# Attention, experts and channel mixer on one core: weights wait in idle buffers, wo is turned earlier, gates and splits are cut in parts

## What was changed

- The weights `wk` and `wq` of the second expert pair, and `wo`, are loaded during the attention into tiles that are not yet in use (`nat`, `o32`), not behind the splits into `wraw`. The first `wq` is split by ACT and DVE instead of POOL.
- `wo` is turned right behind the attention, through two banks of `ps_t`, instead of in two fills at unit 1. The value projections use `ps_o` first, the score tiles and their softmax are interleaved with them, and the "k" projections leave PSUM through ACT instead of DVE.
- The gates of the second batch are made in two parts, behind units 7 and 8, not in one behind unit 8.
- POOL splits each block of `w_ch1` in two halves, behind two different units; the fills stand at other units. In the last three units the fill comes before the remaining transposes.
- At the start `n_local` is loaded first, and the first scores wait for two tiles' worth of q and k only.

```diff
-FILL = [(-1, 1, "p", (1, "k")), (-1, 1, "p", (1, "q")), (0, 1, "p", (1, "rest")), (1, 0, "t", 0), (1, 1, "t", 1),
-        (2, 0, "v", NT), (2, 1, "v", NT + 1), (3, 1, "v", NT + 2), (4, 0, "v", NT + 3), (4, 1, "v", NT + 4),
-        (5, 1, "v", NT + 5), (6, 0, "p", (2, "k")),
-        (6, 1, "p", (2, "q")), (7, 1, "p", (2, "rest")), (12, 0, "p", (3, "k")), (12, 1, "p", (3, "q")),
-        (13, 0, "p", (3, "rest")), (13, 1, "n", 0), (14, 0, "n", 1), (14, 1, "n", 2), (15, 1, "r", 0), (16, 1, "m", 0),
-        (17, 1, "m", 1), (18, 0, "m", 2), (18, 1, "w", 0), (19, 1, "w", 1), (20, 1, "w", 2), (22, 1, "n", 3)]
-GATES_1_AT = 8
-W1_BEHIND = {4: 0, 7: 1, 10: 2, 15: 3, 17: 4, 20: 5, 21: 6, 22: 7}
+W1_PLACE = (0, 1, 2, 0, 1, 3, 4, 2)
+FILL = [(-1, 1, "p", (1, "k")), (-1, 1, "p", (1, "q")), (0, 1, "p", (1, "rest")), (1, 1, "v", NT), (2, 1, "v", NT + 1),
+        (3, 1, "v", NT + 2), (4, 0, "v", NT + 3), (4, 1, "v", NT + 4), (5, 1, "v", NT + 5), (6, 0, "p", (2, "k")),
+        (6, 1, "p", (2, "q")), (7, 1, "p", (2, "rest")), (9, 1, "w", 0), (10, 1, "w", 1), (11, 1, "p", (3, "k")),
+        (12, 1, "p", (3, "q")), (13, 1, "p", (3, "rest")), (14, 1, "n", 0), (15, 1, "n", 1), (16, 1, "n", 2),
+        (17, 1, "r", 0), (18, 1, "m", 0), (19, 1, "m", 1), (20, 1, "m", 2), (22, 0, "w", 2), (23, 0, "n", 3)]
+GATES_1_AT = (7, 8)
+W1_BEHIND = {3: [(0, 0)], 4: [(0, 1)], 5: [(1, 0)], 6: [(1, 1)], 11: [(2, 0)], 12: [(2, 1)], 13: [(3, 0)], 14: [(3, 1)],
+             15: [(4, 0)], 16: [(4, 1)], 17: [(5, 0)], 18: [(5, 1)], 19: [(6, 0)], 20: [(6, 1)], 23: [(7, 0), (7, 1)]}
...
-WO_BEHIND = {0: (12, 13), 1: (14, 15), VMIX_BEHIND: (16,)}
+WO_BEHIND = {0: (10, 11), 1: (12, 13), VMIX_BEHIND: (14,)}
...
+        qk_raw = nat[:, 0:KT, :]
+        wo_raw = o32[:, 1, :, 0:DM]
...
+            sp.dma_start(cnt64[:, 0:2], t["n_local"].bitcast(I32).partition_broadcast(P)).then_inc(counts_in, 16)
             sp.dma_start(rel[:, 0:3 * P], t["rel"][:, 0:3 * P]).then_inc(dist_in, 16)
-            sp.dma_start(cnt64[:, 0:2], t["n_local"].bitcast(I32).partition_broadcast(P)).then_inc(counts_in, 16)
...
+            def load_late_weights():
+                load_qk("wq", qk_first, P, 0, wq_in)
+                load_wv()
+                load_qk("wk", qk_raw, 0, 1, wqk_in)
+                load_qk("wq", qk_raw, P, 1, wqk_in)
+                sp.dma_start(wo_raw, t["wo"]).then_inc(wo_in, 16)
...
                     elif p == 4:
-                        load_qk("wq", P, 0, wq_in)
-                    elif p == 5:
-                        load_wv()
+                        load_late_weights()
...
-            act.dma_start(qT[:, 0, :], t["q"][0, 0]).then_inc(qk_in[0], 16)
-            act.dma_start(kT[:, 0, 0:2 * P], t["k"][0, 0, :, 0:2 * P]).then_inc(qk_in[0], 16)
+            act.dma_start(qT[:, 0, 0:2 * P], t["q"][0, 0, :, 0:2 * P]).then_inc(first_in, 16)
+            act.dma_start(kT[:, 0, 0:2 * P], t["k"][0, 0, :, 0:2 * P]).then_inc(first_in, 16)
+            act.dma_start(qT[:, 0, 2 * P:S], t["q"][0, 0, :, 2 * P:S]).then_inc(qk_in[0], 16)
...
+            def split_wq_hi():
+                act.wait_ge(wq_in, 16)
+                act.activation(wqk_h[:, :, 0:P], wq_raw, ACT.Copy).then_inc(wq_hi, 1)
...
+                    if d == N_DUO:
+                        split_wq_hi()
...
+            def split_wq_lo():
+                dve.wait_ge(wq_hi, 1)
+                dve.tensor_tensor(wqk_l[:, :, 0:P], wq_raw, wqk_h[:, :, 0:P].bitcast(F32), ALU.subtract).then_inc(wq_lo, 1)
...
             take_keys()
-            take_values()
+            for n in range(2):
+                dve.wait_ge(woT_hi, n + 1)
+                dve.tensor_tensor(woT_l[:, 2 * n:2 * n + 2, :], ps_t[:, n, :].rearrange("p (c n) -> p c n", c=2),
+                                  woT_h[:, 2 * n:2 * n + 2, :].bitcast(F32), ALU.subtract).then_inc(woT_lo, 1)
...
-            for v in range(AHEAD):
-                m_attend(v)
+            take_values((0, 1))
+            m_attend(0)
+            m_attend(1)
+            take_values((2, 3))
+            m_attend(2)
+            take_values((4, 5))
+            order_experts(0)
             gates(0)
...
-                if v == GATES_1_AT:
+                if v == GATES_1_AT[0]:
+                    order_experts(1)
+                elif v == GATES_1_AT[1]:
                     gates(1)
...
             pe.wait_ge(evac_dve, N_UNIT - ACT_EVACS)
+            pe.wait_ge(wo_in, 16)
+            for n in range(2):
+                for k in range(2):
+                    c = 2 * n + k
+                    for e in range(EP):
+                        last = pe.transpose(ps_t[:, n, (2 * k + e) * P:(2 * k + e + 1) * P],
+                                            wo_raw[:, e, c * P:(c + 1) * P], ident[:, :])
+                last.then_inc(woT_done, 1)
             pe.wait_ge(wl_done, WV)
+            pe.wait_ge(xl_done, X_PARTS * HP * B)
             for n in range(NT):
                 if n == 2:
                     m_scores(0)
                     m_scores(1)
+                elif n == 4:
+                    m_scores(2)
                 project_values(n)
-            pe.wait_ge(xl_done, X_PARTS * HP * B)
-            m_scores(2)
             fill(-1, 1)
             for v in range(M_UNIT + 1):
                 if v < M_UNIT:
                     m_transposes(v, slice(0, 2))
                 if v + AHEAD < M_UNIT:
                     m_scores(v + AHEAD)
-                if v < M_UNIT:
                     m_transposes(v, slice(2, None))
-                fill(v, 0)
+                    fill(v, 0)
+                else:
+                    fill(v, 0)
+                    if v < M_UNIT:
+                        m_transposes(v, slice(2, None))
```

More of the change, by code:

```diff
@@ L41 @@
 X_PARTS = NT // 2
-QK_IN = 5 * 16
+QK_IN, QK_IN_0 = 5 * 16, 4 * 16
 M_UNIT = B * EP * NT
@@ L240, in build @@
         ps_later = ps_t[:, :, :].rearrange("p a n -> p (a n)")[:, 0:S], ps_o[:, 0:S]
-        ps_v = [ps_t[:, 0, :], ps_t[:, 1, :], ps_o[:, 0:512], ps_o[:, 512:1024]]
+        ps_v = [ps_o[:, 0:512], ps_o[:, 512:1024], ps_t[:, 0, :], ps_t[:, 1, :]]
+        v_place = (0, 1, 2, 3, 0, 2)
         halves = (slice(0, 64), slice(64, P))
@@ L271, in mixed_part @@
             return lambda x: x[:, :, HI], ps_fill.rearrange("p (c n) -> p c n", c=EP)
+        wq_raw = wraw[:, 0, 0:KT * 256].rearrange("p (k n) -> p k n", k=KT)[:, :, P:2 * P]
         def by_unit(x):
@@ L284, in build @@
         qk_in, v_in = ([sem(f"{n}_in{p}") for p in range(B * HP)] for n in ("qk", "v"))
-        wk_in, wq_in, wv_in, wqk_in, wo_in, mix_in, causal_in = (sem(n) for n in (
-            "wk_in", "wq_in", "wv_in", "wqk_in", "wo_in", "mix_in", "causal_in"))
+        first_in, wk_in, wq_in, wv_in, wqk_in, wo_in, mix_in, causal_in = (sem(n) for n in (
+            "first_in", "wk_in", "wq_in", "wv_in", "wqk_in", "wo_in", "mix_in", "causal_in"))
         narrow_step = sem("narrow_step")
@@ L300, in build @@
             sem("m_" + n) for n in ("s", "sub", "exp", "safe", "inv", "norm", "t", "evac", "pv", "o"))
-        woT_hi, woT_lo = sem("woT_hi"), sem("woT_lo")
+        woT_done, woT_hi, woT_lo = sem("woT_done"), sem("woT_hi"), sem("woT_lo")
+        wq_hi, wq_lo = sem("wq_hi"), sem("wq_lo")
         w1_in = [sem("w1_in0"), sem("w1_in1")]
@@ L362, in load_values, with load_qk @@
                     [FIRST, NT - 2, P])).then_inc(v_in[p], 16)
-            def load_qk(n, at, pr, done):
-                dst = wraw[:, 0, 0:KT * 256].rearrange("p (k n) -> p k n", k=KT)[:, :, at:at + P]
+            def load_qk(n, raw, at, pr, done):
                 src = t[n].rearrange("p (k n) -> p k n", k=KT)[:, :, pr * P:(pr + 1) * P]
-                sp.dma_start(dst, src).then_inc(done, 16)
+                sp.dma_start(raw[:, :, at:at + P], src).then_inc(done, 16)
+            qk_first = wraw[:, 0, 0:KT * 256].rearrange("p (k n) -> p k n", k=KT)
             def load_wv():
@@ L384, in _ @@
             load_keys(0)
-            load_qk("wk", 0, 0, wk_in)
             sp.dma_start(ident[:, :], t["ident"]).then_inc(ident_in, 16)
+            load_qk("wk", qk_first, 0, 0, wk_in)
             load_values(0)
@@ L396, in _ @@
                     elif p == 4:
-                        load_qk("wq", P, 0, wq_in)
-                    elif p == 5:
-                        load_wv()
+                        load_late_weights()
             with sp.Else():
                 load_constants()
-                load_qk("wq", P, 0, wq_in)
-                load_wv()
+                load_late_weights()
+                sp.wait_ge(first_in, 32)
                 for p in range(2):
-                    sp.wait_ge(qk_in[p], QK_IN)
+                    sp.wait_ge(qk_in[p], QK_IN if p else QK_IN_0)
                     sp.wait_ge(v_in[p], 48)
@@ L431, in _ @@
                     sp.wait_ge(g_back, 16 * (p + 1))
[L434 to L438, removed]
             def load_w1(j):
                 if j == 0:
-                    sp.wait_ge(wl_done, WQK_1)
```

(128 more changed lines are left out.)

10 lines of the change are left out of this document (1 added, 9 removed).

## The program it belongs to

```python
# 1. banded attention with 8 global keys and 96 local ones, B=2, H=8, S=768, D=64
scores = scale * q @ k.T - slope * dist          # kept where global or local
x = softmax(scores) @ v                          # x: (2, 768, 512)
# 2. four causal experts, the two best by gate are used
logits = x @ w_gate                              # (2, 768, 4); top 2, softmax over them
for e in range(4):
    q, k, v = x @ wq[e], x @ wk[e], x @ wv[e]    # 64 columns each
    y += gate[e] * (causal_softmax(scale * q @ k.T) @ v @ wo[e])
# 3. mixer
u = y + (U @ V applied along the sequence)(y)
out = u + relu(u @ w_ch1) @ w_ch2                # 512 -> 2048 -> 512
```

## Where the time went without the edit

| what | value |
|---|---|
| time, median of 3 runs | 489.29 us (489.08 to 491.78) |
| profiled execution's own time | 491.36 us |
| span of the profiled execution | 489.5 us |
| PE busy | 454.3 us (93%) |
| DVE / ACT / POOL busy | 186.5 / 166.3 / 183.8 us (38 / 34 / 38%) |
| DMA moved | 33.48 MB |

### One profiled run, no edit

How to read it: one execution, slowest core, us unless ns; L and a number is a source line. 1 busy time by engine, 2 the same in 40 slices (tenths; PEclk the granted TensorE clock), 3 DMA queues, 4 the chain that set the end, 5 groups by cost and what they waited for, 6 DMA issues and landing times.

```text
span 489.5 us, 8467 instructions
## 1 busy us (share of the span) xinstructions
PE 454.3 (93%) x3192; PEld 374.9 (77%) x3192; DVE 186.5 (38%) x569; ACT 166.3 (34%) x448; POOL 183.8 (38%) x278
## 2 busy tenths in 40 slices
PE   1899999897699979899899999999999999999997
PEld 1677777775487757668799888888887888888886
DVE  3788987253433543444216022222113022212212
ACT  1988886121454453465523011111112011111012
POOL 1777777906545442646703022222222022222210
PEclk9999999999899979899999999999999999999999
DMA  6989840210111010111011011111111022211103
GB/s 208 270 216 254 239 143 1 88 45 0 44 46 44 1 43 1 44 44 45 1 44 43 22 44 43 44 43 44 32 37 41 23 82 65 82 56 40 43 1 129
DMA packets 29961, 33.48 MB, mean 68 GB/s; under 512 B 9472, under 2 KB 19584, under 8 KB 29920
## 3 DMA queue, kind: packets, MB, share of 16 engines
q1 hardware_dynamic: 29488, 32.40, 22.9%
q10 hardware_dynamic: 432, 0.53, 0.3%
HBM read 29.77 MB, written 3.15 MB: 67 GB/s over the span
## 4 chain that ended last, share of the span: by engine, by line
PE 78%; POOL 6%; DVE 6%; issue 5%; ACT 3%; DMA 1%; SPq 1%; DVEq 0%; POOLq 0%; ACTq 0%
PE ps_s L1149 25%; PE ps_o L1149 21%; PE ps_t L1149 12%; PE ps_t L1401 3%; PE ps_o L1418 3%; PE ps_s L1385 3%; PE ps_o L1197 3%; PE ps_t L1177 3%; PE ps_s L1164 3%; ACT prob L598 2%; DVE prob L812 2%; POOL prob L537 1%; DMA kT<-in_k 1%; POOL prob L565 1%; PE ps_o L1328 1%
## 5 line engine op out<-in xcount | busy, mean ns | idle before, releaser
L481 POOL TENSOR_TENSOR fl<-fraw,fh 128x512 fp32r<-128x512 f32 x32 | 41.5, 1296 | 187.3 <-DVE fh L1093 187.3
L598 ACT ACTIVATE prob<-prob,smin 128x256 f32<-128x256 f32 (+3 forms) x144 | 77.7, 541 | 47.9 <-DVE smin L812 47.1
L767 ACT ACTIVATE hidh<-ps_o 128x768 fp32r<-128x768 f32 x32 | 26.0, 812 | 183.3 <-PE ps_o L1149 183.3
L1132 DVE SCALAR_TENSOR_TENSOR hidl<-ps_o,hidh 128x768 fp32r<-128x768 f32 x32 | 30.7, 958 | 94.7 <-ACT hidh L767 94.7
L537 POOL TENSOR_SCALAR prob<-prob,sinv,one 128x256 f32<-128x256 f32 (+1 forms) x96 | 50.9, 545 | 14.5 <-DVE sinv L837 14.5
L1149 PE MATMUL ps_s<-hidh,fh 128*128 128x512 f32 x128 | 50.9, 398 | 0.0
L1149 PE MATMUL ps_s<-hidh,fl 128*128 128x512 f32 x128 | 50.7, 396 | 0.0
L1149 PE MATMUL ps_s<-hidl,fh 128*128 128x512 f32 x128 | 50.3, 393 | 0.0
L565 POOL TENSOR_SCALAR prob<-prob,sinv,gate 128x128 f32<-128x128 f32 (+5 forms) x48 | 34.1, 720 | 35.2 <-DVE sinv L851 35.2
L1149 PE MATMUL ps_o<-xh,w_late 128*128 128x512 f32 (+1 forms) x160 | 42.9, 339 | 0.0
L1093 DVE CAST fh<-fraw 128x512 fp32r<-128x512 f32 x32 | 14.4, 449 | 72.7 <-PE ps_t L1149 72.7
(11 more groups left out here) (174 smaller groups left out, 986.7 us busy)
## 6 DMA issues: line engine op xcount, KB each, us to landing
fraw<-in_w SPq DMA_DIRECT2D x32, 256.0 KB, 2.7
wraw<-in_w SPq DMA_DIRECT2D x8, 512.0 KB, 3.2
kT<-in_k SPq DMA_DIRECT2D x16, 224.0 KB, 4.1
vN<-in_v SPq DMA_DIRECT2D x8, 384.0 KB, 4.8
out<-prob SPq DMA_DIRECT2D x12, 256.0 KB, 2.7
qT<-in_q SPq DMA_DIRECT2D x7, 384.0 KB, 3.2
vB<-in_v SPq DMA_DIRECT2D x8, 192.0 KB, 4.8
kT<-in_k SPq DMA_DIRECT2D x7, 128.0 KB, 3.7
```

What stands on the lines that cost most here:

```text
L481: return pool.tensor_tensor(lo, raw, hi.bitcast(F32), ALU.subtract)
L598: act.activation(prob_s, prob_s, ACT.Exp, bias=smin[:, col:col + 1], scale=-1.0, accum_out=ssum[:, col:col + 1]).then_inc(done, 1)
L767: act.activation(hidh[:, f % 2, :], ps_o[:, 0:S], ACT.Relu).then_inc(hidh_done, 1)
L1132: dve.scalar_tensor_tensor(hidl[:, f % 2, :], ps_o[:, 0:S], 0.0, hidh[:, f % 2, :].bitcast(F32), ALU.max, ALU.subtract).then_inc(hidl_done, 1)
```

## Timing with the edit

Run time went down by 3.3%.

The new kernel takes 474.60 us (median of 4, 474.12 to 474.95); beside it the kernel before took 490.53 us. The ratio is 0.9672 (0.9644 to 0.9701): 16 us less. The profiled execution took 474.87 us.

A forecast was written before the change was run, and what follows sets the result against it. TensorE, busy for 93% of the span, was taken to bound the kernel, so only its waits and the slow clock behind them could go. Savings of 13.1 us less 1.6 us for new waits gave 478 us, range 472.5 to 483.5 us.

The forecast's parts named there:

- The turned wo: Before the second turned wo: of a 4.0 us wait, 2.5 us would go, plus 0.5 us for the clock.
- The gates of the second batch: At 170 us: shorter POOL work and gates in two parts save 2 us of wait and 2 us of clock.
- The mixer's fills: The 1.8 us wait (nat) and small waits around it: fills spread to one per unit give 1.5 us.
- The start and the first units: Savings: first scores 0.8 us, first q projection 1 us, "k" projection (mk) 1.7 us, scores (smin) about 1.1 us.
- The way to the other side: Keys of pair 5 or 6 come 5 us late behind about 1.3 MB more queued weights; TensorE waits twice: 491 us.
- New waits at the end: In the last units, which get w_ch1 blocks late: new waits, 1.6 us taken off the saving.

## Afterwards

### Why the prediction was right, point by point

The forecast was 478 us, from 13.1 us of removed waits less 1.6 us for new ones; the kernel took 474.6 us against 490.5 us. That the total came so near is in part luck: three terms, priced at 8.5 us together, were worth 16.5 us, while the fourth, priced at 4.6 us, was worth nothing and the 1.6 us of new waits did not come where they were expected. The main cause was named rightly: TensorE was busy for 93% of the span, its work did not change, and the change took away its waits between the attention and the mixer. Its idle time fell by 10.6 us, and the same matmuls took 5.8 us less, nearly all of it because the clock no longer fell to its lower level behind those waits. The two largest parts are a wait of 4.0 us for the turned wo and one of 3.15 us beside the gates, each with a slow clock behind it: about 6 us each.

- **The turned wo, forecast 3 us, was 6.1 us.** The weight had been turned at the first expert units through the one bank that all side work shares. The turned half lay there until ScalarE had done two exponentials that stood ahead in its order, and TensorE waited 4.0 us. With that turning put back alone, the kernel took 481.5 us, the wait was 4.0 us again and the clock 0.84 over the next 10 us. The forecast counted 2.5 of the 4.0 us, because GpSimd's splits of wo and V would go on holding up the softmax. They do go on, and TensorE waits 1.2 us for the softmax at unit 1, as it did before (1.5 us). But nothing of the 4.0 us is left. The split of V did delay the two exponentials, by up to 1.8 us as an estimate from VectorE's wait of 1.8 us for it, but TensorE met that delay through the shared bank alone. The clock, forecast at 0.5 us, had lost 1.7 us (0.94 and 0.89 over two stretches of 10 us). And the 1.1 us of turning itself now hides behind the attention in a wait of 1.0 us for the last part of x, so it is nearly free. This term was short by most, 3 us.
- **The gates of the second batch, forecast 4 us, were 6.1 us.** The forecast said shorter POOL work and the gates in two parts. Either of two things is a cure by itself, no whole block beside the gates or the gates in two parts, and they are not additive: gates in one part alone 475.3 us, the whole block back beside them alone 475.0 us, both together 479.5 us. The new kernel has halves, and has them behind later units; whether shorter work in the same place is enough was not tried. The cause of the wait is that a 96-column comparison on VectorE, 0.25 us alone, took 2.3 to 2.4 us beside GpSimd's 2.4 us subtraction, while ScalarE stood waiting for its result before it could empty the transposes' bank. In the kernel before TensorE then waited 3.15 us and its clock was 0.66 over 10 us. The Trainium skill, "SBUF — State Buffer", section "Who interferes with whom", says that a VectorE instruction with two SBUF inputs contends with a GpSimd instruction that reads SBUF, and that the lock on the ports they share is exclusive. The traces agree in three kernels: the two end within 0.12 us of each other, and comparisons of the same shape beside an idle GpSimd take 0.25 us. Of the 6.1 us, 4.1 come back with the collision (15.0 us from unit 9 to unit 11 against 10.9 us). The rest is likely the two products of 2.8 us that now stand there and give TensorE work while it would wait (2.1 us of wait and a clock of 0.83 came back, not 3.15 us and 0.66); that was not isolated.
- **The mixer's fills, forecast 1.5 us, were 4.3 us.** Packed again, they brought back 2.2 us of waits for the shared bank, 1.8 us of time in this stretch, and a whole time of 476.9 us. The forecast left out the clock, which had fallen behind the old 1.8 us wait (0.83 over 200 to 210 us, 1.7 us lost); packing alone did not bring that back, and why is open.
- **The start and the first units, forecast 4.6 us together, were 0.** This step failed. The waits that it named did shrink: 1.2 us before the first q projection and 1.1 us before a score are gone, and 1.7 us behind the "k" projection (mk) became 0.7 us, with 0.5 us more behind "q" (mq). But earlier first scores were taken as time won, and nothing was set against the reordered first loads. The scores do start 0.9 us earlier (9.2 against 10.1 us). But wk then lands at 12.5 us, not 10.9 us; GpSimd splits it ahead of its first scaling, TensorE waits 1.5 us for that, and its clock is 0.90 and 0.93 over the two stretches from 10 to 30 us. The second pair begins 1.0 us later than before and the third 1.5 us. Loading wk ahead of ident again gave nothing (475.6 us), so what delays it is open. What the first stretch lost, the smaller waits behind the attention won back by unit 1, and the 1.1 us of turning found room there.
- **The way to the other side** was late keys behind the weights that moved ahead in the DMA queue. It is real but small as a rule: TensorE waits 0.9 us for the keys of pair 5 in the new kernel's trace. In one variant two of six executions took 480 us and not 474 to 475, and the profiled one of them had 2.6 us of this wait with the half clock behind it. Whether the moved weights are the cause was not tried.
- **New waits at the end, 1.6 us taken off,** did not come: from the mixer's first hidden tile on, both kernels take 225.1 us. New waits did come, 1.7 us for GpSimd and 1.2 us for keys, but in the attention.

So the errors were of size and of two kinds: terms with a clock behind them were priced at about half, and the start, where VectorE, ScalarE and GpSimd are busy for 63 to 76% of the stretch from 10 to 20 us, was priced as if TensorE were alone.

### What to carry to other kernels

Price a wait of the bounding engine with the clock behind it: here 10.6 us of idle took 5.8 us of slow matmuls along. A tiny operation that shows ten times its usual length was here held by a neighbour; look for what ends at the same moment, and remember that an engine which runs ahead stands beside another unit's work than its program order suggests. Before starting a stage earlier, look at which loads are pushed back for it and who waits for them.

### What the runs showed of the hardware that was not expected

- A VectorE operation of 96 or of 24 columns is held for the whole of a 2.4 us GpSimd subtraction (2.34, 2.42 and 2.42 us in three kernels). VectorE's softmax operation on PSUM scores beside GpSimd's 1.04 us cast kept its 0.96 us.
- A wait of 1.5 us in the first pair, with one of 0.2 us right behind it, was followed by some time at the lower clock of 1.2 GHz (granted clock 0.90 over 10 to 20 us and 0.93 over 20 to 30 us). So was one of 1.8 us at unit 14 of the kernel before (0.83 over 200 to 210 us), while 1.4 us in the kernel with packed fills was not followed by any (1.00 over 190 to 210 us).
